# Multiplications of ones ahead of the first scores, and first keys and queries in small transfers on two queues

### What is the reference?

```python
B, H, S, D = 2, 8, 1152, 64
q_pool = q.reshape(B, H, S // 2, 2, D).mean(axis=3)
scores = q_pool @ k.transpose(0, 1, 3, 2) / np.sqrt(D)
attn = softmax(scores)                      # 576 x 1152 per head
x = heads_side_by_side(attn @ v)            # 1152 x 512
h = x @ moe_w_in                            # 512 -> 2048
x = softplus(h) @ moe_w_out                 # 2048 -> 512
xn = x / rms(x) * rms_g
g, val = xn @ w_gate, xn @ w_val            # 512 -> 1536
out = (silu(g) * val) @ w_out               # 1536 -> 512
```

### Which lines change?

The loads of the first head are cut anew. Columns 0 to 383 of the keys, the first tile's queries, the other keys and the second tile's queries are loaded in this order, the lower 64 partitions by the SyncE queue and the upper 64 by the ScalarE queue; the rest of the queries follows on the SyncE queue, and the identity and the gain on the ScalarE queue. ScalarE waits for the first key columns ahead of its first copy, and for the others ahead of the second. GpSimd waits for the second tile's queries ahead of their split, and for the rest ahead of the 256-column split. TensorE multiplies `ones` by `ones` 16 times as soon as VectorE has set them, and four times on either side of the second tile's scores, where two stood behind them. Its wait for the identity moves from the start to the third tile.

```diff
-WARM_UP = 18
+WARM_UP = 16
...
             def load_first():
-                for half in (slice(0, D), slice(D, P)):
-                    sp.dma_start(q_raw[half, 0, :, 0:P], queries(0)[:, :, 0:P]).then_inc(q0_in.sem, 16)
-                sp.dma_start(k_raw[0:D, 0, :], kT[0:D, :]).then_inc(k_in[0].sem, 16)
-                for half in (slice(0, D), slice(D, P)):
-                    sp.dma_start(q_raw[half, 0, :, P:Q], queries(0)[:, :, P:Q]).then_inc(q_in[0].sem, 16)
+                low, second, rest = slice(0, D), slice(P, 2 * P), slice(SC, S)
+                sp.dma_start(k_raw[low, 0, 0:SC], kT[0:D, 0:SC]).then_inc(k0_in.sem, 16)
+                sp.dma_start(q_raw[low, 0, :, 0:P], queries(0)[:, :, 0:P]).then_inc(q0_in.sem, 16)
+                sp.dma_start(k_raw[low, 0, rest], kT[0:D, rest]).then_inc(k_in[0].sem, 16)
+                sp.dma_start(q_raw[low, 0, :, second], queries(0)[:, :, second]).then_inc(q1_in.sem, 16)
+                for half in (low, slice(D, P)):
+                    sp.dma_start(q_raw[half, 0, :, 2 * P:Q], queries(0)[:, :, 2 * P:Q]).then_inc(q_in[0].sem, 16)
                 sp.dma_start(v_raw[:, 0, :, :].rearrange("p j d -> p (j d)"), v[0:P, :]).then_inc(v_in[0].sem, 16)
...
                     if first and t0 == 0:
+                        pool.wait_ge(q1_in.sem, q1_in.more(2 * 16))
+                    if first and t0 == 1:
                         pool.wait_ge(q_in[0].sem, q_in[0].more(2 * 16))
...
-            act.dma_start(k_raw[D:P, 0, :], kT[0:D, :]).then_inc(k_in[0].sem, 16)
+            high, first_q = slice(D, P), qT[0:D, :].rearrange("p (a q) -> p a q", a=2)
+            act.dma_start(k_raw[high, 0, 0:SC], kT[0:D, 0:SC]).then_inc(k0_in.sem, 16)
+            act.dma_start(q_raw[high, 0, :, 0:P], first_q[:, :, 0:P]).then_inc(q0_in.sem, 16)
+            act.dma_start(k_raw[high, 0, SC:S], kT[0:D, SC:S]).then_inc(k_in[0].sem, 16)
+            act.dma_start(q_raw[high, 0, :, P:2 * P], first_q[:, :, P:2 * P]).then_inc(q1_in.sem, 16)
...
-            act.wait_ge(first_in.sem, first_in.more(2 * 16))
+            act.wait_ge(k0_in.sem, k0_in.more(2 * 16))
             for gi in range(NG):
+                if gi == 1:
+                    act.wait_ge(first_in.sem, first_in.more(2 * 16))
...
                     if first and k == 1:
+                        keep_warm(4)
                         scores(k, ps_s1)
-                        keep_warm(2)
+                        keep_warm(4)
...
                     if first and k == 2:
+                        pe.wait_ge(const_in.sem, const_in.more(16))
                         pe.wait_ge(s_free.sem, s_free.more())
...
-            pe.wait_ge(const_in.sem, const_in.more(16))
+            pe.wait_ge(const_pe.sem, const_pe.more())
+            keep_warm(WARM_UP)
             head_pair(first=True, begin=True)
```

More of the change, by code:

```diff
@@ L179, in attention_mlp_program @@
         q_in, k_in, v_in = ([ch(f"{x}_in{par}") for par in range(2)] for x in "qkv")
-        q0_in, first_hi, first_lo = ch("q0_in"), ch("first_hi"), ch("first_lo")
+        k0_in, q0_in, q1_in, first_hi, first_lo = (ch(x) for x in ("k0_in", "q0_in", "q1_in", "first_hi", "first_lo"))
         first_in, first_split, first_apart = k_in[0].also(), first_lo.also(), first_lo.also()
```

### What does the profiler show before the change?

One profiled execution on the slowest core, in us unless ns is written; L12 is line 12 of the kernel. 1 busy time (PEld: TensorE's weight loads), 2 busy tenths in 40 slices (PEclk: granted clock), 3 DMA queues, 4 the chain that ended last, 5 costly groups with the idle time before them and its releaser, 6 DMA issues.

```text
span 690.2 us, 12258 instructions
## 1 busy us (share of the span) xinstructions
PE 675.2 (98%) x4980; PEld 665.8 (96%) x4980; DVE 368.9 (53%) x509; ACT 365.4 (53%) x612; POOL 371.3 (54%) x386
## 2 busy tenths in 40 slices
PE   4999999999999999999999999999999999999998
PEld 4999999999999989999999999999999999999997
DVE  3889898988989843431336454104442216454401
ACT  4888787887878866542334333224553224433310
POOL 5887977878788526443325434433433442543440
PEclk9999999999999999999999999999999999999999
DMA  7634527164371232232222332325233231323211
GB/s 175 161 82 120 128 62 189 30 162 97 94 161 30 79 94 77 77 92 77 77 77 79 90 85 85 92 78 150 88 82 87 80 89 45 102 84 93 83 55 69
DMA packets 31416, 64.87 MB, mean 94 GB/s; under 512 B 5248, under 2 KB 5888, under 8 KB 31360
## 3 DMA queue, kind: packets, MB, share of 16 engines
q1 hardware_dynamic: 29840, 61.36, 33.7%
q10 hardware_dynamic: 1520, 2.72, 1.2%
HBM read 61.67 MB, written 2.40 MB: 93 GB/s over the span
## 4 chain that ended last, share of the span: by engine, by line
PE 93%; ACT 2%; DVE 2%; DMA 1%; POOL 1%; issue 0%; SPq 0%; DVEq 0%; POOLq 0%
PE ps L763 21%; PE ps L761 20%; PE ps L760 20%; PE ps L723 10%; PE ps L710 10%; PE ps L700 6%; PE ps L701 6%; DMA q_raw<-in_qT 1%; ACT big_hi L408 1%; ACT prob L412 1%; DVE q_raw L635 1%; DVE prob L550 0%; PE ps L838 0%; DVE big_lo L557 0%; ACT w_hi L402 0%
## 5 line engine op out<-in xcount | busy, mean ns | idle before, releaser
L378 POOL TENSOR_TENSOR w_lo<-k_raw,w_hi 128x512 fp32r<-128x512 f32 x136 | 178.4, 1315 | 251.3 <-ACT w_hi L402 251.0
L760 PE MATMUL ps<-xt_hi,w_hi 128*128 128x288 f32 x640 | 178.1, 293 | 0.0
L761 PE MATMUL ps<-xt_lo,w_hi 128*128 128x288 f32 x640 | 178.0, 294 | 0.0
L763 PE MATMUL ps<-xt_hi,w_lo 128*128 128x288 f32 x640 | 137.0, 295 | 0.0
L402 ACT CAST w_hi<-k_raw 128x512 fp32r<-128x512 f32 x136 | 83.6, 615 | 98.6 <-PE ps L763 97.1
L761 PE MATMUL ps<-big_lo,w_hi 128*128 128x288 f32 x448 | 125.7, 295 | 0.0
L760 PE MATMUL ps<-big_hi,w_hi 128*128 128x288 f32 x448 | 125.3, 295 | 0.0
L761 PEld LDWEIGHTS ps<-xt_lo,w_hi 128*128 128x128 f32 x640 | 120.2, 188 | 0.1
L760 PEld LDWEIGHTS ps<-xt_hi,w_hi 128*128 128x128 f32 x640 | 120.2, 188 | 0.1
L550 DVE TENSOR_SCALAR_CACHE_REDUCE prob<-ps 128x1152 f32<-128x1152 f32 x72 | 97.7, 1356 | 26.1 <-PE ps L701 23.3
L408 ACT CAST big_hi<-ps 128x512 fp32r<-128x512 f32 (+1 forms) x144 | 89.1, 641 | 36.8 <-PE ps L710 35.8
(11 more groups left out here) (67 smaller groups left out, 867.5 us busy)
## 6 DMA issues: line engine op xcount, KB each, us to landing
k_raw<-in_w_stream SPq DMA_DIRECT2D x136, 256.0 KB, 2.6
k_raw<-in_kT SPq DMA_DIRECT2D x31, 288.0 KB, 4.5
q_raw<-in_qT SPq DMA_DIRECT2D x30, 288.0 KB, 5.6
v_raw<-in_v SPq DMA_DIRECT2D x16, 288.0 KB, 6.1
out_x<-prob ACTq DMA_DIRECT2D x8, 288.0 KB, 2.3
inv_wide<-inv_rows SPq DMA_DIRECT2D x8, 144.0 KB, 4.1
inv_wide<-inv_rows SPq DMA_DIRECT2D x8, 128.0 KB, 3.6
inv_rows<-row_cols SPq DMA_DIRECT2D x32, 1.1 KB
```

The costliest lines, as they stand in the source:

```text
L378: g.tensor_tensor(w_lo[:, s, :], w_raw[:, s, :], w_hi[:, s, :].bitcast(F32), ALU.subtract).then_inc(w_ready.sem, 1)
L760: mm(dst[:, half], wh, x_h[:, half], start=start, stop=False)
L761: mm(dst[:, half], wh, x_l[:, half], start=False, stop=False)
L763: done = mm(dst[:, half], wl, x_h[:, half], start=False, stop=stop)
```

### How long did it take before?

| | us |
|---|---|
| time, median of 3 executions | 695.07 (693.26 to 696.99) |
| profiled execution, its own time | 692.09 |
| its span | 690.2 |
| TensorE matmul busy | 675.2 (98%) |
| VectorE busy | 368.9 (53%) |
| ScalarE busy | 365.4 (53%) |
| GpSimd busy | 371.3 (54%) |
| chain that ended last, share of TensorE | 93% |

### Did it help?

Change in run time: -0.33%.

The kernel with the change took 692.03 us (median of 9, 691.15 to 692.55), the kernel before beside it 694.23 us (median of 9, 693.20 to 696.99): ratio 0.9967, 95% interval 0.9957 to 0.9976, or 2.2 us less. In a later series the same change took 692.03 us against 693.64, ratio 0.9979 (0.9964 to 0.9994), or 1.6 us less.

A forecast was written before the change was run, and what follows sets the result against it. The prediction took TensorE, full from 20 us on, to bound the kernel, so only the ramp through GpSimd could shrink. It summed 695.07 - 1.1 = 694.0 us and predicted 693.9 us, between 692.0 and 695.7.

The forecast's parts named there:

- ramp through GpSimd: Before 20 us: the chain waits for the remaining queries until 9.01 us, then runs through GpSimd's splits until 13.77.
- gain by the second tile's own transfer: First head's loads: with its own transfer, the second tile's split is done near 9.2 us, no longer behind the last landing.
- TensorE full behind it: From 20 us on: TensorE is busy 5.00 of 5.00 us, so what comes off the ramp comes off the end.
- the term of the ramp: Start of the 256-column split: 9.2 to 9.6 instead of 10.60 us, 1.0 to 1.4 us less; small transfers could cost 0.2.
- The price of small transfers: First head's loads: small transfers and one more issue on the queue could cost 0.2 us of the gain.
- the 7.7 forecast: Second tile's queries: another 128 KB behind the same first 0.7 MB should land near 7.7 us.
- The 256-column split starts when the other queries land, at 9.2 to 9.6: GpSimd in the ramp: this split waits only for the other queries' landing, instead of starting at 10.60 us.
- The early keys and the ones only feed slack: First two tiles: first matmul at about 7.2 instead of 8.30 us and faster TensorE shorten nothing; third tile waits for GpSimd.
- the 7 us forecast: Ones ahead of the first scores: 32 records from about 1.6 us take at most some 6 us, ending near 7.
- The feared loss to the other side: Ramp: slow ones push second tile's scores behind 10.6, third's behind 14, next keys land late; 1 us longer, 696.1; slower: 0.03.

### Why was the prediction right about the mechanism and half the size?

**The main cause** is that GpSimd's split of the second tile's queries no longer stands behind the landing of all queries of the first head. It ran in that transfer's shadow after the change, and the 256-column split, on which the third tile's scores hang, followed at 9.37 us instead of 10.60. With the whole change in place and only GpSimd's wait for all queries put back ahead of the second split, the third tile's scores started at 13.61 us instead of 12.60 and 12.62, and the time was 693.36 us instead of 692.03. From 25 to 240 us TensorE is busy 214.9 of 215 us in all eight profiles, so what the ramp loses the end loses. The prediction said this: ramp through GpSimd, gain by the second tile's own transfer, TensorE full behind it. It held. The profiled executions bear it out one by one: their own time less the start of the third tile's scores is 679.3 to 679.8 us in all eight, once 1.05 us are added to the first one before and 1.52 are taken from the second one after, for TensorE's pace in the MLPs (told below).

**The size was forecast at 1.1 us, and 2.2 were measured, 1.6 in the later series.** The step that failed is the term of the ramp, 1.0 to 1.4 us less up to 0.2 for small transfers, read from one profile of the kernel before. For that profile it is right: 13.81 to 12.60 is 1.21 us. But that execution was the earliest of its kind. The old transfers landed the last queries at 9.01 us there, at 9.23 with the ones added and the old transfers kept, and at 9.98 in the same code run again, and the third tile started at 13.81, 14.07 and 14.94, mean 14.27. With the new transfers and the new waits it started at 12.60, 12.31 (no ones added) and 12.62, mean 12.51. The difference of the means is 1.76 us, and the transfers without any added ones took 691.83 us against 693.63, 1.8 less. Three executions of a kind are few, but the medians agree with them: less the 679.4 us above, an estimate from the profiled executions, 693.63 us puts the old third tile at 14.2 and the 694.23 of the first series at 14.8, while 692.03, the same in both series, puts the new one at 12.6.

About 1.0 us of the 1.76 is the order of the second split. Some 0.7 is that the chain started earlier even with the wait put back (13.61 against the mean of 14.27). The times show less of that part: 693.36 us against 693.64, ratio 0.9993 (0.998 to 1.0005), in which no gain at all is still possible. Why the last queries then landed before 9 us was not taken apart; issuing on both queues, the smaller pieces and chance are all open. The price of small transfers was not seen: the second tile's queries landed at 7.22 us, ahead of the 7.7 forecast.

**The equal spans were a second warning that one profile is one execution.** The first profiled execution of the kernel before took 692.09 us, below all nine of its timed ones (693.20 at the lowest). It had the early landing, and it was the only one of eight profiles whose first MLP product ran at 306 matmuls in 40 us (starts 131.7 ns apart) instead of 299 or 300 (134.4 ns). From the last idle time ahead of the MLPs to the sum of squares it took 327.36 us, all others 328.40 or 328.41, but for one with 329.93. Adding 1.05 us for the pace and 0.46 for the mean ramp (14.27 less 13.81) to its 692.09 gives 693.6, the median of the 31 later executions (693.63). This was open to the prediction: the profiled execution's own time stood outside the range of the three timed ones (693.26 to 696.99). The prediction subtracted from 695.07, a median of three, which nine executions made 694.23; so 693.9 was high by this start as well as by the term.

**"The 256-column split starts when the other queries land, at 9.2 to 9.6"** came out at 9.37, but for another reason. The last queries were there by about 8.85 us (issued at about 4.25, 4.6 to landing). GpSimd was late, not the transfer: its second split began at 7.36, sooner than the 7.7 forecast, and took 2.0 us instead of 1.46, since VectorE's subtraction on the keys ran from 7.29 to 8.58 beside it. With the wait put back the same three operations began at 8.92, after VectorE was done, and took 0.46, 0.30 and 0.45 us against 0.81, 0.49 and 0.46. The Trainium skill, SBUF — State Buffer, "Who interferes with whom", says that a VectorE instruction with two SBUF inputs contends with a GpSimd instruction that reads SBUF; these durations agree. Two errors, an early landing and a slow split, cancelled, so the 9.37 is luck. With the transfers alone the reason given was the right one: GpSimd ended the second split sooner, waited 0.27 us for the last queries and began at 9.08.

**"The early keys and the ones only feed slack"** was right for the ones, and for the early keys it was right about the wait but thin on the slack. The ones alone, on the old transfers, took 693.74 us, ratio 1.000 (0.9991 to 1.0009). The new transfers without them had the third tile at 12.31. The ones also ended later than the 7 us forecast: 32 records took 6.65 us and held the first scores until 8.11, and in a second execution 5.33 us. Part of that is a slip in the sum, as 8 times 0.76 us from 1.6 on ends at 7.7, and part is the pace, 0.21 us apiece and not 0.19 for as long as it was slow.

With the second tile's queries apart but the keys whole and late, the gain was 1.0 us (ratio 0.9985), and the third tile started at 13.01, 0.05 us behind GpSimd's end at 12.96: it still waited for GpSimd. The 0.41 us to the whole change's 12.60 are GpSimd's as well, as its 256-column split began at 9.78 and not at 9.37. But TensorE was nearly as late. From the keys' landing at 6.97 it ran two tiles at 0.32 us per matmul and two multiplications of ones that end at 13.29 by the profile's model, and the second matmul of the third tile started 0.45 us behind the first instead of 0.28. So both paths to the third tile had nearly the same length there. With the early keys TensorE idled ahead of the third tile again, 0.37 and 0.50 us with the ones and 0.25 without them. Whether the early keys also helped GpSimd to its earlier start is not shown.

**The feared loss to the other side**, ones and keys in the way of the second and third tile, did not come: the second tile's scores started at 10.04 us and the third's at 12.60, not behind 10.6 and 14. The next head's keys, issued 0.7 us later, made GpSimd wait 0.56 us with the transfers alone and 0.40 in a second execution of the whole change, not in the first. With the transfers alone the scores behind that wait started at 17.97 us, still ahead of the 18.26 of the whole change.

### What carries over to other kernels?

Where an in-order engine prepares several pieces of an operand, give each piece a transfer and a wait of its own, so that work on the first pieces is done while the last is on its way; then look for the next path of nearly the same length before stopping. Warming TensorE ahead of work that waits for another engine bought nothing here, as its quicker matmuls only waited longer. For an effect of 1 or 2 us, don't take the size from one profile: compare its own time with the range of the timed ones first, and when it lies outside, profile the unchanged kernel again.

### What did the runs show of the hardware?

- **Landing times scatter.** The same transfers in the same order on the same queue, issued at the same 3.54 us, landed at 9.01, 9.23 and 9.98 us in three executions. The ones cannot be blamed for it, as the latest of the three had none ahead of the first scores. The Trainium skill, DMA: Bandwidth & Descriptors, "Issuing engines are not separate DMA queues", says that transfers issued from different engines run on the same 16 DMA engines and interleave. The traces fit it: from 5 to 10 us the core's DMA engines moved 233 to 256 GB/s in the four executions with the new order and 236 to 242 in the three with the old one.
- **TensorE's pace in two dense stretches had two values** at the same granted clock of 1.00 and without idle time: 306 or 300 matmuls of the same form in 40 us (131.7 or 134.4 ns apart). It held for the whole stretch and changed from one execution to the next: from 260 to 300 us, in the first product, it was quick in one profile of eight, and from 370 to 410 us slow in one of eight. Each case is worth 1.0 to 1.5 us of the time. What sets it is open; the kernel before had both values in the first product in its two profiles, so the change is not needed for either.
- **The granted clock's column hid the ramp.** It reads 1.00 from 0 on in every profile, while the matmuls of 384 columns start 0.32 us apart in the first two tiles of the kernel before, 1.2 columns per ns and so the level of 1.2 GHz, and 0.17 from the third tile on, 2.26 per ns and so near the level of 2.4. With the ones ahead of them the first scores are 0.17 apart. The ones themselves start 0.21 us apart at first and 0.11 later, and the moment of the rise differed: 4.6, 4.9 and 7.6 us in three profiles whose ones all began at 1.70. In the first microseconds the distance of the starts has to be read, not the column.
